# Attention units inside the chunks of a dense layer: probabilities scaled in small pieces, and one wait of TensorE moved behind the turning of q

**Profiler page.** The page is one execution under the profiler, slowest core; times in us unless marked ns, Lnnn a source line. Parts: engine busy times, 40 slices in busy tenths (PEclk is TensorE's granted clock), DMA queues, the critical chain, the costliest instruction groups (busy, mean ns, idle before and its releaser), DMA issues. The chain is left out here.

```text
span 884.8 us, 21102 instructions
## 1 busy us (share of the span) xinstructions
PE 833.3 (94%) x7658; PEld 755.2 (85%) x7658; DVE 520.7 (59%) x1424; ACT 407.8 (46%) x1006; POOL 320.5 (36%) x331
## 2 busy tenths in 40 slices
PE   7879999999999999999999999939999999999995
PEld 5667879888888898898898989839999999999995
DVE  4768856656756656664534444367766766766620
ACT  4656554445535534444444444403454454454461
POOL 5651122202202211220000000007676786787782
PEclk9979999999999989999999999967999999999998
DMA  9965521320321222201101000006625615616511
GB/s 208 256 165 149 140 67 41 94 72 20 92 79 41 65 77 73 51 35 38 49 1 49 0 24 1 8 17 218 217 63 185 226 53 206 222 48 216 201 54 44
DMA packets 99302, 85.49 MB, mean 97 GB/s; under 512 B 63665, under 2 KB 71857, under 8 KB 99249
## 3 DMA queue, kind: packets, MB, share of 16 engines
q1 hardware_dynamic: 93808, 74.74, 29.0%
q0 software_dynamic: 3072, 9.44, 3.6%
q10 hardware_dynamic: 2368, 0.59, 0.4%
HBM read 70.60 MB, written 14.16 MB: 96 GB/s over the span
## 5 line engine op out<-in xcount | busy, mean ns | idle before, releaser
L520 PE MATMUL PS<-xs,W 128*128 128x256 f32 x1728 | 239.7, 290 | 1.3 <-DVE xT L430 1.3
L520 PEld LDWEIGHTS PS<-xs,W 128*128 128x128 f32 x1728 | 228.3, 194 | 12.6 <-issue 3.5
L520 PE MATMUL PS<-W,g 128*128 128x512 f32 x864 | 223.6, 396 | 5.1 <-DVE g L663 4.3
L520 PEld LDWEIGHTS PS<-W,g 128*128 128x128 f32 x864 | 152.5, 188 | 36.5 <-DVE g L663 8.2
L627 ACT ACTIVATE scratch<-PS,minus 128x256 f32<-128x256 f32 x144 | 68.2, 474 | 221.7 <-DVE scratch L654 221.7
L654 DVE TENSOR_SCALAR scratch<-PS 128x256 f32<-128x256 f32 x144 | 61.0, 424 | 119.8 <-PE PS L520 119.3
L439 POOL TENSOR_TENSOR P<-P,top 128x640 f32<-128x640 f32 x11 | 13.9, 1260 | 243.6 <-DVE top L389 243.6
L1533 POOL TENSOR_TENSOR w1s<-w1r,w1s 128x512 fp32r<-128x512 f32 x64 | 80.8, 1286 | 28.5 <-ACT w1s L1421 28.2
L1328 PE MATMUL PS<-ehs,w2s 128*128 128x288 f32 x256 | 80.8, 316 | 0.0
L1328 PE MATMUL PS<-exs,w1s 128*128 128x288 f32 x256 | 80.4, 314 | 0.3 <-DVE exs L1479 0.3
L663 DVE TENSOR_TENSOR g<-g_sb,g 128x256 fp32r<-128x256 f32 x144 | 77.8, 540 | 0.1
(11 more groups left out here) (198 smaller groups left out, 1425.9 us busy)
## 6 DMA issues: line engine op xcount, KB each, us to landing
w1r<-in_moe_w SPq DMA_DIRECT2D x16, 1024.0 KB, 5.0
w2r<-in_moe_w SPq DMA_DIRECT2D x16, 1024.0 KB
vd<-in_v SPq DMA_DIRECT2D x16, 288.0 KB
xt<-xT SPq DMA_DIRECT2D x16, 288.0 KB, 2.2
y<-scratch SPq DMA_DIRECT2D x18, 256.0 KB, 2.1
vw<-in_v SPq DMA_DIRECT2D x34, 128.0 KB, 2.7
scratch<-in_moe_w_in SPq DMA_DIRECT2D x8, 512.0 KB, 5.9
scratch<-in_moe_w_out SPq DMA_DIRECT2D x8, 512.0 KB, 5.2
```

The lines of the kernel that those rows point to most:

```text
L520: r = pe.matmul(psum, wsel(w[i]), xsel(x[j]), start=first and t == 0, stop=last and t == 2)
```

**Timings so far.**

- time, median of 3 runs: 884.99 us (881.09 to 885.32)
- profiled execution, its own time: 886.55 us
- its span: 884.8 us
- mean granted TensorE clock: 0.966
- TensorE matmul busy: 833.3 us, 94%
- VectorE busy: 520.7 us, 59%
- ScalarE busy: 407.8 us, 46%
- GpSimd busy: 320.5 us, 36%

**Computes.**

```python
def _attn_ref(q, k, v):              # 4 batches, 8 heads, 576 positions, 64 wide
    ...
    q_d, k_d, v_d = means over groups of 4 positions
    out_d = sm_attn(q_d, k_d, v_d)   # full softmax attention, 144 x 144
    out_up = np.repeat(out_d, factor, axis=2)
    mask = np.abs(pos[:, None] - pos[None, :]) < factor
    scores = np.where(mask, scale * q @ k.T, -1e9)
    attn = exp(scores - max) / (sum + 1e-09)
    return out_up + attn @ v         # banded attention added
# x = attention output as (2304, 512)
# h = x @ w_in (512 -> 2048); g = piecewise quadratic of h; y = g @ w_out
# logits = y @ w_gate (8 experts); balanced assignment of tokens in order of logits;
# out = per expert relu(y @ w1) @ w2 (1024 wide)
```

**Change tried.** The scaling of the probabilities on GpSimd, one instruction for P (128 x 640) and one for Pd (72 x 576), becomes five instructions for P and two for Pd, from unit 4 on; the semaphores are raised behind the last piece, as before. Units 0 to 3 keep one instruction each. On TensorE the wait for the logits' copy, which stood ahead of the turning of q and k in step 1, now stands between the two.

```diff
-        def pe_turn_qk(pe, n, T, last):
+        def pe_turn_qk(pe, n, T, last, emptied=None):
...
             if last is not None:
                 pe.wait_ge(od_ready, last + 2)
+            if emptied is not None:
+                pe.wait_ge(lg_out, emptied)
             for j in range(TJ):
...
-        def pool_probs(pool, n):
+        def pool_probs(pool, n, small=True):
             pool.wait_ge(rden_ready, n + 1)
-            p = P[:, :, :, :].rearrange("p g h k -> p (g h) k")
-            pool.tensor_tensor(p, p, rden[:, :, :].rearrange("p g h -> p (g h)").unsqueeze(2).to_broadcast([128, 2 * G, KB]),
-                               ALU.mult).then_inc(probs, 1)
+            each = 1 if small else G
+            for a in range(0, G, each):
+                p = P[:, a:a + each, :, :].rearrange("p g h k -> p (g h) k")
+                x = pool.tensor_tensor(p, p, rden[:, a:a + each, :].rearrange("p g h -> p (g h)").unsqueeze(2).to_broadcast([128, 2 * each, KB]),
+                                       ALU.mult)
+            x.then_inc(probs, 1)
             pool.wait_ge(rdend_ready, n + 1)
-            pd = Pd[:, :, :, :].rearrange("p h c s -> p (h c) s")
-            pool.tensor_tensor(pd, pd, rdend[:, :, :].rearrange("p h c -> p (h c)").unsqueeze(2).to_broadcast([DP, 4, SD]),
-                               ALU.mult).then_inc(probsd, 1)
+            each = 1 if small else 2
+            for a in range(0, 2, each):
+                pd = Pd[:, a:a + each, :, :].rearrange("p h c s -> p (h c) s")
+                x = pool.tensor_tensor(pd, pd, rdend[:, a:a + each, :].rearrange("p h c -> p (h c)").unsqueeze(2).to_broadcast([DP, 2 * each, SD]),
+                                       ALU.mult)
+            x.then_inc(probsd, 1)
...
                 if s == at["turn"]:
-                    pe_turn_qk(pe, n, TM, n - 1)
+                    pe_turn_qk(pe, n, TM, n - 1, c + 1 if s == 1 else None)
...
                     pe_logits(pe, c)
-                    if units:
-                        pe.wait_ge(lg_out, c + 1)
                 pe_units(pe, c, units, s)
...
-                    pool_probs(pool, n)
+                    pool_probs(pool, n, small=False)
```

**Forecast.** The prediction took TensorE to bound the kernel where the change acts. From 885.0 us it took 2.5 us for the moved wait and 0.8 us for chunk 0's wait for g: 881.7 us, range 878.0 to 885.5.

**Effect.** Run time went down by 0.64%.

The kernel with the change took 878.11 us (median of 7 runs, 876.36 to 879.07), the kernel before, in runs beside it, 883.79 us (7 runs, 881.09 to 885.32): 5.7 us less, a ratio of 0.9936 with a 95% interval of 0.9919 to 0.9953. The profiled execution has a span of 876.4 us against 884.8 us, so this pair of traces shows more, 8.4 us, than the medians.

What follows compares the result with a forecast made beforehand.

Steps and rivals of the forecast that it cites:

- the term for the small pieces: In chunk 0, splitting the GpSimd scaling was counted as 0.8 us less, from TensorE's longest wait for g.
- q is turned without the wait, 5 x 0.5 = 2.5 us less: Second step of five chunks: q no longer waits for the logits' copy, only k does; about 0.1 of 0.59 us stays.
- In the steady chunks the longer hold is hidden, and smaller pieces uncover nothing: Steady chunks: GpSimd scaling stretched VectorE's subtraction to 1.36 us, but TensorE had no idle time behind it; no gain.
- 0.8 us in chunk 0, from the longest wait for g: Chunk 0, where VectorE also splits weights: the 1.5 us wait for g stands just behind a scaling; 0.8 us less.
- the probabilities are scaled over 1 us before they are turned: Small pieces cost GpSimd some start-up, but the probabilities' turning comes over 1 us after they are done; nothing added.
- The rival that had the probabilities come late in eleven units by 0.4 us each: Seven scaling instructions for two delay the probabilities' turning: 887 us; slower by over 0.5% had chance 0.07.
- VectorE's copies and reductions move ahead with TensorE: Behind the turning of q and k, VectorE's copies and reductions follow TensorE and move ahead; no separate size given.

**Why the prediction was right, and where its steps missed.**

The forecast was 881.7 us, 3.3 us under the 885.0 known then, in a range of 878.0 to 885.5; 878.11 us lies 0.1 us inside its lower end. The direction was right and the size too small: 5.7 us were measured. A gain of over 0.5% had been given a chance of 0.36, behind 0.57 for a smaller change. That the time is inside the range is in part luck, since no term of the sum stood for the clock, and the term for the small pieces did not come.

- **Main cause.** TensorE's wait for the logits' copy, moved from ahead of the turning of q to behind it. With that half alone the kernel took 878.93 us against 882.64 us (ratio 0.9950, interval 0.9928 to 0.9972), and in the trace the chunks with attention units behind chunk 0 took 297.0 us, against 296.9 us with the whole change and 304.8 us before.
- **"q is turned without the wait, 5 x 0.5 = 2.5 us less": right.** TensorE's idle time of 0.59 us ahead of q is gone and 0.09 us of it is left ahead of k. A kernel that kept the wait but filled it with products took 2.9 us more in those chunks (299.9 us) than the one with the wait moved (297.0 us).
- **The clock behind the wait: a term that was missing from the sum.** The forecast priced only the idle time that TensorE spent waiting for the logits' copy. In the trace of before, TensorE's granted clock was 0.77 to 0.85 in stretches of 8 us right behind four of the five waits of up to 0.59 us, which means that for a part of them it ran at 1.2 in place of 2.4 GHz; ahead of the fall TensorE had made 16 products of 8 columns in 1.85 us and then stood idle. A chunk with one such fall took about 62.1 us and one without 61.1 us. Counting all seven traces, 10 of 15 empty waits had a fall behind them (three kernels that kept the wait, one trace each), and none of 20 places where the wait was moved or filled (four kernels, one trace each). So idle time there and a slow clock go together, and removing either the wait (7.8 us) or only its emptiness (4.9 us) shortened the chunks in the traces. The Trainium skill, "TensorE: Matmul & The Clock Gate", section "A second HAM failure mode: psum-queue depth-cycling", tells of a kernel whose short idle times between groups of matmuls make the clock swing between its two levels. The traces here agree with it as far as short idle times go, with a single one of 0.59 us ahead of a fall.
- **How much of the measured time is the clock is not settled.** Filling the wait with products that nobody reads brought 1.3 us in the median (ratio 0.9987, interval 0.9968 to 1.0007), less than the 4.9 us in the trace; two kernels with a slightly longer wait, empty and filled, took 885.76 and 885.99 us. Moving the wait brought 2.4 us more than filling it (878.93 against 881.31 us), which fits the idle time. The remaining 1.3 us fit the clock, but could be nothing. Another split comes out of the mean granted clock of the single runs. The seven runs of before at 0.977 or more have a median of 880.0 us, 2.6 us under that of all 29 and only 1.1 us above the kernel with the wait moved. And the filled kernel still had three runs of 884.9 to 885.0 us at 0.966 to 0.968, where its one trace shows no fall in these chunks. So the clock's part of the 3.7 us that the moved wait brought is somewhere from nothing to 2.6 us. Single traces overstated the gain: the profiled execution of before took 886.55 us, where the medians of that kernel lay between 882.6 and 884.1 us.
- **"In the steady chunks the longer hold is hidden, and smaller pieces uncover nothing": right.** With the small pieces alone VectorE was busy 8.4 us less in those chunks, and the kernel took 884.48 against 882.64 us (ratio 1.0019, interval 0.9993 to 1.0045).
- **"0.8 us in chunk 0, from the longest wait for g": the wait shrank as forecast, but a loss that was put at nothing ate the gain.** That wait fell from 1.52 to 0.61 us with the small pieces, 0.9 us. But the forecast also said that the probabilities are scaled over 1 us before they are turned. That holds for units laid far inside a chunk and not for the one whose probabilities are turned in chunk 0's second step. There TensorE waited 0.91 us in place of 0.44 for P, and 1.47 us in place of 0.34 for Pd. The five pieces of P took 1.83 us in place of 1.26. That puts the scaling of Pd wholly beside VectorE's splitting of a block of weights, and its two pieces took 2.27 us in place of 1.15. From the products ahead of the two turnings to those behind them TensorE took 8.2 us with the small pieces and 6.5 us without, in two traces of each: 1.7 us lost. From there to the first copy of the logits it took 65.4 in place of 66.9 us: 1.5 us gained, the wait for g among it. So gain and loss about cancel. The rival that had the probabilities come late in eleven units by 0.4 us each came true in this one unit and in no other. The timelines show it, before and then after (start, duration, idle time before):

```profile
61.44 1.26 POOL L454 TENSOR_TENSOR P<-P,rden 128x640 f32<-128x640 f32 x1
62.66 1.15 POOL L458 TENSOR_TENSOR Pd<-Pd,rdend 72x576 f32<-72x576 f32 x1
62.75 0.77 PE L288 MATMUL PS<-ident,P 128*128 128x128 f32 x5 [0.44 <-POOL P L454]
63.24 1.64 DVE L701 TENSOR_TENSOR W<-scratch,W 128x1024 fp32r<-128x1024 f32 x1 [1.88 <-ACT W L684]
63.85 0.77 PE L298 MATMUL PS<-ident,Pd 72*72 72x72 f32 x8 [0.34 <-POOL Pd L458]
```

```profile
61.52 2.27 POOL L465 TENSOR_TENSOR Pd<-Pd,rdend 72x288 f32<-72x288 f32 x2
61.54 1.72 DVE L707 TENSOR_TENSOR W<-scratch,W 128x1024 fp32r<-128x1024 f32 x1 [1.88 <-ACT W L690]
61.61 0.76 PE L290 MATMUL PS<-ident,P 128*128 128x128 f32 x5 [0.91 <-POOL P L458]
63.84 0.77 PE L300 MATMUL PS<-ident,Pd 72*72 72x72 f32 x8 [1.47 <-POOL Pd L465]
```

- **"VectorE's copies and reductions move ahead with TensorE": right, and they stay just as tight.** Behind the turning of k, VectorE copies and sums for 0.76, 0.75 and 0.74 us before it comes to g, and TensorE waits 0.39 us for it. At full clock this wait is there before and after; where the clock had fallen it was hidden, so 0.4 us of what a fall costs is got back there. The net cost of about 1 us a fall has this in it.

**What to carry to other kernels.**

The idle time may not be the whole price of a wait of the engine that bounds the kernel: look at the granted clock of the next few us in several instances of the same place, and compare instances with a fall and without one. If a wait protects only one of two things that follow, put it ahead of that one. Shortening work that is hidden behind another engine (8.4 us of VectorE here) brought nothing, and splitting an operation cost time where its result was awaited at once, so the units at the seams of the schedule are to be looked at apart from the steady ones.

**What the runs showed of the hardware.**

Splitting an operation on GpSimd cost time of its own. Whole groups of the stretch from 74 to 420 us, before and after (busy us, mean ns of one):

```profile
L454 POOL TENSOR_TENSOR P<-P,rden 128x640 f32<-128x640 f32 x11 | 13.9, 1261 | 20.1 <-DVE rden L413 20.1
```

```profile
L458 POOL TENSOR_TENSOR P<-P,rden 128x128 f32<-128x128 f32 x55 | 24.3, 475 | 20.1 <-DVE rden L415 20.1
```

A fifth of the work took 475 ns, over a third of 1261. Five back to back took 1.83 us at 59.73 us, where VectorE was mostly idle, and 2.19 us at 232.98, where VectorE worked on g between them; its two operations on g then took 0.66 and 0.62 us, where 0.41 is their fastest. So the two engines held each other up. VectorE's subtraction for g, which took up to 1.37 us before, took at most 0.97 us after. Its operation that reads PSUM alone stayed at 0.42 us beside the same GpSimd work. The Trainium skill, "GPSIMD Engine Reference", section "Specifications", says that GpSimd shares its SBUF interfaces with VectorE and contends with VectorE instructions that have two SBUF inputs; the subtraction has two, and the trace agrees.

The time of the experts, which no kernel here changes, was 306.0 to 309.5 us in the seven traces, so a single trace cannot carry a difference of 1 or 2 us of the whole; the stretch that a change touches has to be compared with itself.
